# Attention, mixture of experts and gated FFN on one core: a pair's value products in four visits instead of five

## What was changed

The tuple that deals the 18 blocks out to the five slots becomes 5, 5, 5, 0, 3 in place of 3, 6, 3, 3, 3, and an empty visit is skipped.

```diff
-    VISITS = (range(0, 3), range(3, 9), range(9, 12), range(12, 15), range(15, NK))
+    VISITS = (range(0, 5), range(5, 10), range(10, 15), range(0), range(15, NK))
...
-                if from_pair(p, 1):
+                if VISITS[s] and from_pair(p, 1):
                     values(p - 1, 1 - u, uses - 1 + u, VISITS[s])
```

## The computation

```python
scores = scale * np.matmul(q, k.transpose(0, 1, 3, 2))
...
scores = scores + bias.transpose(2, 0, 1)[None, :, :, :]     # bias from a small network on log distances
scores = scores - np.max(scores, axis=-1, keepdims=True)
attn = np.exp(scores)
attn = attn / (np.sum(attn, axis=-1, keepdims=True) + 1e-09)
return np.matmul(attn, v).astype(np.float32)
...
x = _moe_ref(x=x, **moe_kwargs)        # one expert of eight for each token
return _moe2_ref(x=x, **moe2_kwargs)   # RMS norm, then silu(x Wg) * (x Wv) Wo
```

## The kernel as it stood

| | before |
|---|---|
| median of three runs | 1017.32 us |
| the profiled execution, its own time | 1017.27 us |
| its span in the profile | 1015.2 us |
| granted TensorE clock, mean | 0.994 |
| PE busy | 981.8 us (97%) |
| DVE busy | 772.1 us (76%) |
| ACT busy | 419.6 us (41%) |
| value products, L594: busy, count, mean | 100.5 us, x4608, 294 ns |
| scores, L470 (khi and klo): busy | 100.1 us and 90.1 us |
| bias and maximum, L641: busy, count | 103.9 us, x144 |
| value products, first and last start | 73.9 and 287.7 us |

### Profiler output for the unedited kernel

The page is one execution under the profiler, slowest core; times in us unless marked ns, Lnnn a source line. Parts: engine busy times, 40 slices in busy tenths (PEclk is TensorE's granted clock), DMA queues, the critical chain, the costliest instruction groups (busy, mean ns, idle before and its releaser), DMA issues.

```text
span 1015.2 us, 26561 instructions
## 1 busy us (share of the span) xinstructions
PE 981.8 (97%) x10129; PEld 856.8 (84%) x10130; DVE 772.1 (76%) x1197; ACT 419.6 (41%) x830; POOL 199.2 (20%) x192
## 2 busy tenths in 40 slices
PE   6888999999999999999999999999999999999997
PEld 2357888888888999999999999888888888888996
DVE  8998999999957378574654899786777787767674
ACT  7975666666626356353532433211221122112211
POOL 1045666555305112221110000010010001000101
PEclk9979999999999999999999999999999999999999
DMA  4883968686427656244221800030110011000100
GB/s 152 307 301 141 304 208 281 198 275 202 118 79 260 209 179 220 96 131 143 80 70 59 284 2 1 1 97 1 42 41 0 0 31 42 1 1 1 42 1 31
DMA packets 66567, 117.51 MB, mean 116 GB/s; under 512 B 27120, under 2 KB 36384, under 8 KB 64464
## 3 DMA queue, kind: packets, MB, share of 16 engines
q1 hardware_dynamic: 62480, 103.45, 30.4%
q0 software_dynamic: 4032, 13.37, 4.0%
HBM read 91.41 MB, written 25.40 MB: 115 GB/s over the span
## 4 chain that ended last, share of the span: by engine, by line
PE 87%; DVE 1%; issue 1%; ACT 1%; DMA 0%; POOL 0%; POOLq 0%; DVEq 0%
PE psum L1832 29%; PE psum L1840 14%; PE psum L1317 11%; PE psum L1326 11%; PE psum L594 9%; PE psum L470 8%; PE psum L608 2%; PE psum L1303 1%; PE psum L910 1%; DVE f_eg L1785 0%; DMA e_xin<-x_tokens,r_idx 0%; PE psum L1366 0%; PE psum L930 0%; DVE f_alo L1772 0%; POOL e_xin L1273 0%
## 5 line engine op out<-in xcount | busy, mean ns | idle before, releaser
L1785 DVE RECIPROCAL f_eg<-f_eg 128x512 f32<-128x512 f32 (+1 forms) x60 | 181.5, 3026 | 0.0
L1751 ACT ACTIVATE f_eg<-psum 128x512 f32<-128x512 f32 (+1 forms) x60 | 33.4, 556 | 316.9 <-PE psum L1832 316.9
L1832 PE MATMUL psum<-f_x,f_ghi 128*128 128x384 f32 (+2 forms) x480 | 137.9, 368 | 0.4 <-DVE f_x L1644 0.4
L1832 PE MATMUL psum<-f_x,f_vhi 128*128 128x384 f32 (+2 forms) x480 | 137.3, 367 | 0.0
L702 ACT ACTIVATE a_pr<-a_sc,a_nmax 128x576 f32<-128x576 f32 x144 | 110.8, 770 | 60.3 <-DVE a_nmax L641 60.0
L641 DVE CUSTOM_DVE_ANT_0 a_sc<-psum,a_bias 128x576 f32<-128x576 f32 x144 | 103.9, 743 | 14.3 <-issue 7.8
L1718 POOL DMA_INDIRECT out<-f_ob,f_cols x18 | 17.8, 986 | 458.0 <-ACT f_ob L1735 318.2
L594 PE MATMUL psum<-a_pt,a_v 32*64 32x128 f32 (+1 forms) x4608 | 100.5, 294 | 4.9 <-issue 3.7
L470 PE MATMUL psum<-a_khi,a_qs 128*128 128x288 f32 x320 | 100.1, 333 | 4.8 <-DVE a_nmax L641 3.6
L652 DVE STREAM_TRANSPOSE a_pt<-a_pr 128x576 f32<-128x576 f32 x144 | 104.1, 757 | 0.0
L1832 PEld LDWEIGHTS psum<-f_x,f_ghi 128*128 128x128 f32 x480 | 89.2, 188 | 13.5 <-DVE f_x L1644 0.6
(11 more groups left out here) (245 smaller groups left out, 2096.1 us busy)
## 6 DMA issues: line engine op xcount, KB each, us to landing
a_v<-v SPq DMA_DIRECT2D x16, 1152.0 KB, 5.7
e_raw<-ew SPq DMA_DIRECT2D x16, 1024.0 KB, 5.5
bias_ihj<-b_res SPq DMA_DIRECT2D x36, 288.0 KB, 2.8
a_bias<-bias_ihj SPq DMA_DIRECT2D x16, 576.0 KB, 6.6
a_qraw<-q SPq DMA_DIRECT2D x15, 576.0 KB, 5.5
a_kraw<-k SPq DMA_DIRECT2D x15, 576.0 KB, 6.4
xn_t<-e_yn SPq DMA_DIRECT2D x8, 576.0 KB, 3.1
x_tokens<-a_xp SPq DMA_DIRECT2D x64, 64.0 KB, 4.7
```

The source lines that it names most:

```text
L1751: e.activation(self.eg[:, k % 2, 0:w], self.g_ps[k % 2][:, 0:w], ACT.Exp, scale=-1.0).then_inc(self.s_e, 1)
L1785: e.reciprocal(x, x).then_inc(self.s_c, 1)
L1832: mm = e.matmul(acc[:, 0:width], a, b, start=(q == 0 and i == 0), stop=(q == KD - 1 and i == 2))
```

## On the chip

Run time stayed within half a per cent, up by 0.32%.

| | before | after |
|---|---|---|
| median, 18 runs each | 1018.14 us | 1021.87 us |
| ratio to before, 95% interval | | 1.0032 (1.0024 to 1.0040) |
| the profiled execution's span | 1015.2 us | 1020.2 us |
| granted TensorE clock, mean | 0.994 | 0.990 |
| PE busy | 981.8 us | 982.0 us |

The forecast was 1013.3 us, within 1009.5 to 1018.0 us. The time lies outside the range and on the other side. The two profiled executions took 1017.27 and 1022.34 us, so they differ by more than the medians: 5.07 against 3.73 us.

The account below looks back on a forecast made before the run. TensorE was taken to set attention's pace, VectorE close behind. Saving about 0.27 to 0.33 us in each of fourteen or fifteen pairs, some 4 us, with later stages moving up equally, gave 1013.3 us, range 1009.5 to 1018.0 us.

Parts of the forecast that it names:

- A pair takes 13.83 us: In attention, time from one turn back to the next, with hardly any of it idle on TensorE: 13.83 us.
- A visit costs 0.27 us besides its blocks, so TensorE needs less: Switch between two matmul shapes, about 0.27 us per visit; one visit fewer per pair, so a pair could take 13.56 us.
- A second limit of 13.50 us: Slot 1's first scores to MIX's last, 9.95 us with moved blocks, plus 3.55 us of VectorE work before slot 1 restarts.
- Fourteen or fifteen pairs save some 4 us: Over the attention's pairs, the saving of about 0.27 to 0.33 us each adds up to some 4 us.
- The stages behind move up by as much: Stages after the attention are held by TensorE and start earlier by the same some 4 us.
- The named way to end slower: MIX's scores: 0.53 us slack against 0.82 us added, VectorE waits 0.29 us in 14 pairs; slower by over 0.3%: chance 0.14.

## Afterwards

### Why the prediction was wrong

The main cause of the 3.7 us: TensorE stands still for want of code in the first pass through its loop and in the straight code of the last pair. The change lengthens these stops, and in the profiled executions the clock is down behind the longer ones. The stops, both in front of code that had not arrived, went from 1.85 and 0.89 us to 2.63 and 1.83 us, and the 3.4 us behind each then ran at a granted clock of 0.53 and 0.54 instead of 1.00. With the last pair's blocks alone dealt out as before, the kernel took 1.0004 (0.9988 to 1.0019) of the time of before, not 1.0032. With the loads around the two stops cut to one partition the stops vanished, and the two dealings took the same time, 986.90 us for the old one and 986.85 us for the new one. The packet that brings TensorE's code started 4.9 to 5.2 us after ScalarE's copy out of PSUM, with which the loads begin, and 2.1 to 2.7 us after it with the loads cut. With TensorE's loop written out, so that every pair is fresh code, the kernel took 1049.42 us.

Why moving blocks forward matters: a block of value products is 16 instructions in 0.27 us, while eight instructions of the scores (four weight loads, four matmuls) take 0.53 us. TensorE reaches the missing code after the same number of instructions, but sooner after the loads that hold it up have started: 4.9 us after ScalarE's copy instead of 5.3 us in the first pass (91.99 + 0.89 behind 87.94, against 90.00 + 1.43 behind 86.11), and 5.5 us instead of 6.7 us in the last pair (276.31 - 1.83 behind 268.95, 274.00 - 0.89 behind 266.45). It goes on 7.2 to 7.6 us after the copy in both kernels. In the last pair this earlier arrival (1.1 us) accounts for the longer stop; in the first pass it is half of it (0.4 of 0.8 us), and the other half is that TensorE goes on 0.4 us later behind the copy, for which no run gives the reason.

Step by step:

- "A pair takes 13.83 us": wrong as a base. The pairs alternate between 13.56 and 13.83 us, as the body of TensorE's loop holds two; the mean is 13.67 us. One long pair was read and taken for all.
- "A visit costs 0.27 us besides its blocks, so TensorE needs less": the visit is gone from the trace, but what it gave back is not to be read from the pair, which ran by the second limit then.
- "A second limit of 13.50 us, from slot 1's scores through MIX's to VectorE and back": right in its mechanism. VectorE now waits 0.29 us for MIX's scores in each pair, and the steady pair takes 13.59 us. TensorE's part measures 9.99 us, near the 9.95 forecast, but partly by luck: the forecast began one matmul too early, at slot 0's last scores (184.71 us). From slot 1's own first scores (184.84 us) it was 9.00 us before, so the three moved blocks added 0.99 us, not 0.82. Against a base of 13.67 us the gain per pair is 0.08 us, not 0.27 to 0.33.
- "Fourteen or fifteen pairs save some 4 us": this is the step that turned the sign. It took every pair as the steady one, though the first pass and the last pair run fresh code. The twelve steady pairs together did gain 1.16 us, while pair 2, in the first pass of the loop, lost 1.83 us and the last pair 2.55 us. In the trace before, stops of 1.85 and 0.89 us inside the visits, put down to "issue", were there to be seen.
- "The stages behind move up by as much": the shift was passed on for the loss (last copy 5.2 us later, span 5.0 us longer) and in the profiled executions with the loads cut also for a lead (last copy 0.92 us earlier, span 1.0 us shorter). Their medians, of four executions each, differ by 0.05 us only.
- The named way to end slower, MIX's scores coming 0.29 us late in each of 14 pairs, gave 1021.4 us. That lies near the 1021.87 us measured by luck, as the loss came by another mechanism. The 0.29 us of waiting is there in each pair, and the steady pairs are shorter nonetheless.

The Trainium skill, page "Runtime: NRT & Kernel Launch", section "Instruction fetch mechanics", says that each engine's instructions are streamed in blocks of 16 KiB (256 instructions) over a DMA queue of its own. The trace agrees as to the queue: 29 packets and 0.48 MB on TensorE's in the kernel before, some 16 KB each, and 61 packets with TensorE's loop written out. The same section holds that the fetch is hidden behind the issue of instructions and that kernels prefer full unrolling where possible. Here the measurement decides otherwise: the written-out loop took 1049.42 us against 1021.87 us, and the stops of 1.83 and 2.63 us in the changed kernel delayed its end.

What stays open: how the time of the stretch up to the first copy (1.3 us longer, with a stop of 0.86 us in the third visit) divides, as no run isolated it; and why half clock followed a stop of 1.93 us with the blocks dealt 3, 6, 6, 0, 3 but not one of 1.85 us in the profiled execution of before. So how much of the loss in pair 2 (the first pass) is the clock, and how much of that the change brought about, is not settled by one profile of each kernel.

### What to carry to other kernels

Where TensorE ran code for the first time here, its instructions came over the same DMA engines as the data. Look for idle time put down to "issue" in the middle of a burst of small instructions, and compare its place in the instruction stream, not its time. Dense runs of short matmuls are better not moved ahead of such a place, nor large loads started just before it; the loop body that repeats was free of it here. And before a gain per pair is multiplied, measure the period over many pairs and look at the first and the last apart.

### What the runs showed of the hardware

- A stop for code behind a load burst can cost twice: 2.63 us idle and then about 1.6 us through 3.4 us at a granted clock of 0.53, near the 1.2 GHz level. Behind a stop of 1.85 us it was 1.00.
- The stops need the burst: with the data on the main DMA queue cut from a share of 90% (in 93.0 to 95.5 us) to 0.4% (in 86 to 98 us), TensorE did not stop at that place at all; nor did it in the other dealing of the blocks with the same loads cut.
- The packet of TensorE's code started 4.9 to 5.2 us after the copy that releases the loads, and 2.1 to 2.7 us after it with the loads cut; TensorE went on 2.2 to 2.4 us after the packet's start where it had stopped.
- Writing a loop of 14 pairs out cost 27.55 us, with single stops of up to 3.1 us; the packets on TensorE's instruction queue went from 29 to 61.
